# Attention, MLP and routed experts in one kernel: expert activations made already transposed, W1 loaded per slot, all W2 kept in SBUF

## The diff under test

`first` swaps the operands: 128 columns of W1 are stationary and the 128 rows of x move, so that the hidden values come out with the hidden index on the partitions, as the second layer wants them. `turn_h`, its two PSUM banks and its copies go. W1 (1.57 MB, both parts) is loaded anew for each slot into one of three buffers, two slots ahead, by ScalarE's queue; each of the eight W2 (1.57 MB) is loaded once and stays. The first W1 and W2 are loaded ahead of the last expert splits of phase 1. For room, buffers of phase 1 and the expert weights share one arena.
An expert's last block of rows is moved back so that it ends at the expert's last row; rows that it shares with the block before, or with the front pad, get a destination that is out of range. So only 128 pad rows ahead of each region are left, written at the program's beginning, and `pad_region` goes. TensorE runs 150 small matmuls (`warm_up`) before the stage. The loop becomes straight code for 26 slots, and the conditions for the last are nested.

```diff
 # GpSimd, ScalarE: pads, loads, activations
-            pool.wait_ge(endpad_out, 16 * NE)
...
-            def pad_region(e):
-
-                act.wait_ge(pad_tab_ready, 1)
-                row = act.value_load(pad_tab[0:1, e:e + 1], min_val=e * REG, max_val=e * REG + TOK - HALF)
-                act.dma_start(rows[bass.ds(row, HALF + 128), :].rearrange("(r p) n -> p r n", p=128),
-                              pad_rows[:, :].unsqueeze(1).to_broadcast([128, NC + 1, ROWW])
-                              ).then_inc(endpad_out, 16)
...
-            act.wait_ge(tab_ready, 1)
+            act.wait_ge(row_tab_ready, 1)
             act.wait_ge(scattered, UPD + 16 * NC * 2 * B)
...
+            def load_w1(n):
+
+                e = act.value_load(slot_tab[0:1, 4 * n + 2:4 * n + 3], min_val=0, max_val=NE - 1)
+                act.dma_start(w1_sb[n % 3], wsplit[bass.ds(e, 1)].rearrange("o p n -> (o p) n")[:, 0:2 * UNIT]
+                              ).then_inc(w1_in[n % 3], 16)
...
+            def h_high(n):
+                if n >= 2:
+                    act.wait_ge(slot_done, UP + n - 1)
                 for q in range(2):
...
+                    act.wait_ge(h2_ready, 2 * n + q + 1)
+                    act.activation(hth[:, n % 2, 512 * q:512 * (q + 1)], b_h2[q][:, :], ACT.Relu).then_inc(hh_done, 1)
+
+            def step(n):
+                if n + 1 < SLOTS:
+                    x_high(n + 1)
+                if n + 3 < TABLE:
+                    load_x(n + 3)
+                if n >= 1 and n + 2 < TABLE:
+                    load_w1(n + 2)
+                h_high(n)
...
 # SyncE
+            def load_w2(e):
+
+                for i in range(2):
+                    sp.wait_ge(split_out[i], UP + 16 * (2 * e + 2))
+                if e > 0:
+                    sp.wait_ge(w2_in, 16 * e)
+                sp.dma_start(arena[:, w2_at(e):w2_at(e) + 2 * UNIT], wsplit[e][:, 2 * UNIT:4 * UNIT]
+                             ).then_inc(w2_in, 16)
+
+            sp.dma_start(w1_sb[0], wsplit[0][:, 0:2 * UNIT]).then_inc(w1_in[0], 16)
+            load_w2(0)
             for j in range(FIRST_UNIT[2 * B - 1] // 2, 4 * NE - 1):
                 store_hu(j - 1)
                 load_hu(j + 1)
...
 # TensorE
+            warm_up(150)
             pe.wait_ge(tab_ready, 1)
...
+            def first(n):
+
+                at_second = None
+                pe.wait_ge(w1_in[n % 3], 16 * (n // 3 + 1))
+                pe.wait_ge(x2_done, n + 1)
+                w1 = w1_sb[n % 3]
                 for q in range(2):
...
+                    if n >= 1:
+                        pe.wait_ge(hl_done, 2 * n + q - 1)
+                    for f in range(4):
+                        at = b_h2[q][:, 128 * f:128 * (f + 1)]
+                        for k in range(KD):
+                            o, ks = k * FE + 128 * (4 * q + f), slice(k * 128, (k + 1) * 128)
+                            wh, wl = w1[:, o:o + 128], w1[:, UNIT + o:UNIT + o + 128]
+                            pe.matmul(at, wh, x2h[:, n % 2, ks], start=(k == 0), stop=False)
+                            pe.matmul(at, wh, x2l[:, n % 2, ks], start=False, stop=False)
+                            last = pe.matmul(at, wl, x2h[:, n % 2, ks], start=False, stop=(k == KD - 1))
+                        if n >= 1 and q == 0 and f == 1:
+                            at_second = second_at(n - 1)
                     last.then_inc(h2_ready, 1)
...
+            def step(n):
+                if n + 1 < SLOTS:
+                    turn(n + 1)
+                off = first(n)
+                if n >= 1:
+                    second(n - 1, off)
+
+            turn(0)
+            for n in range(MIN_RUN):
+                step(n)
...
+            def more(n):
...
+                with pe.If(run > n):
+                    step(n)
+                    more(n + 1)
+                with pe.If(run == n):
+                    second(n - 1, second_at(n - 1))
```

More of the change, by code:

```diff
@@ L80, in sem @@
             return ctx.enter_context(nc.semaphore(name))
-        rows = nc.dram_tensor("route_rows", [NE * REG + SPARE * 128, ROWW], F32, kind="Internal").ap()
+        rows = nc.dram_tensor("route_rows", [NE * REG + 128, ROWW], F32, kind="Internal").ap()
         wsplit = nc.dram_tensor("expert_split", [NE, 128, EW], F16, kind="Internal").ap()
@@ L100, in build @@
         pad_rows = sb("pad_rows", [128, ROWW], F32)
[L102 to L109, removed]
+        sizes = [4 * CW, 8 * CW, 2 * NC * DM, NC * DM, NC * DM, 2 * NC * NP * (C + 1), 4 * CW, 8 * DM]
+        edges = [PHASE1_AT + sum(sizes[:i]) for i in range(len(sizes) + 1)]
+        arena = sb("arena", [128, edges[-1] + 2 * UNIT], F16)
+        part = [arena[:, edges[i]:edges[i + 1]] for i in range(len(sizes))]
+        w_sb = part[0].bitcast(F32).rearrange("p (s n) -> p s n", s=2)
+        rk_sb = part[1].bitcast(F32).rearrange("p (s k n) -> p s k n", s=2, k=2)
+        v_sb = part[2].bitcast(F32).rearrange("p (c n) -> p c n", c=NC)
+        vh = part[3].rearrange("p (c n) -> p c n", c=NC)
+        vl = part[4].rearrange("p (c n) -> p c n", c=NC)
+        prod = part[5].bitcast(F32).rearrange("p (c a t) -> p c a t", c=NC, a=NP)
+        inv = part[6].bitcast(F32).rearrange("p (s n) -> p s n", s=2)
+        tok = part[7].bitcast(F32).rearrange("p (s k n) -> p s k n", s=2, k=2)
+        w1_sb = [arena[:, edges[-1]:edges[-1] + 2 * UNIT], arena[:, 0:2 * UNIT], arena[:, 2 * UNIT:4 * UNIT]]
+        w2_at = lambda e: W2_AT + W2_STEP * ((e + 4) % NE)
         pend = sb("pend", [128, NC, NP], F32)
@@ L174, in build @@
         wol = arena[:, o:o + NF * NW].rearrange("p (f n) -> p f n", f=NF)
[L177 to L188, removed]
+        tn = sb("tn", [128, NE], F32)
+        tn_i = sb("tn_i", [128, 2 * NE], I32)
+        t_one = sb("t_one", [128, NE], F32)
+        t_end = sb("t_end", [128, NE], F32)
+        t_step = sb("t_step", [128, NE], F32)
+        t_gap = sb("t_gap", [128, NE], F32)
+        t_first = sb("t_first", [128, 1], F32)
+        slot_no = sb("slot_no", [128, TABLE], F32)
+        t_a = sb("t_a", [128, TABLE, NE], F32)
+        t_b = sb("t_b", [128, TABLE, NE], F32)
+        t_row = sb("t_row", [128, TABLE], F32)
+        t_last = sb("t_last", [128, TABLE], F32)
+        t_exp = sb("t_exp", [128, TABLE], F32)
+        t_x = sb("t_x", [128, TABLE], F32)
+        seen = sb("seen", [128, TABLE], F32)
         slot_tab = sb("slot_tab", [1, 4 * TABLE], I32)
-        end_tab = sb("end_tab", [1, NE], I32)
         run_tab = sb("run_tab", [1, 1], I32)
-        pad_tab = sb("pad_tab", [1, NE], I32)
         gate_sb = sb("gate_sb", [128, 4], F32)
@@ L290, in build @@
         tab_ready = sem("tab_ready")
-        pad_tab_ready = sem("pad_tab_ready")
-        endpad_out = sem("endpad_out")
-        w_in_sem = sem("expert_in")
+        row_tab_ready = sem("row_tab_ready")
+        seen_done = sem("seen_done")
+        w1_in = [sem(f"w1_in{i}") for i in range(3)]
+        w2_in = sem("w2_in")
         x_in = [sem(f"x_in{i}") for i in range(4)]
@@ L408, in _ @@
             load_tok(0, 1, 2)
-            for i in range(3, SPARE):
-                sp.dma_start(rows[NE * REG + 128 * i:NE * REG + 128 * (i + 1), :], pad_rows[:, :]
-                             ).then_inc(pads_out, 16)
+            for i in range(3, NE + 1):
+                sp.dma_start(rows[REG * i:REG * i + 128, :], pad_rows[:, :]).then_inc(pads_out, 16)
             load_w(1, 0, 0)
@@ L464, in _ @@
                 store_hu(j)
[L466 to L469, removed]
-            sp.wait_ge(mm2_done, UP + 2 * B * NF)
[L471 to L480, removed]
+            for i in range(3):
+                sp.wait_ge(x_in[i], 16)
+            sp.wait_ge(w1_in[1], 16)
+            sp.wait_ge(khat_done, 6 * B)
+            sp.wait_ge(qt_done, 6 * B)
+            sp.wait_ge(vl_done, 6 * B)
+            sp.wait_ge(y_evac, UP + 6 * B)
+            for e in range(1, 4):
+                load_w2(e)
+            sp.wait_ge(mm2_done, UP + 2 * B * NF)
+            for e in range(4, NE):
+                load_w2(e)
         @block.gpsimd
@@ L490, in _ @@
             for i, raised in enumerate((scattered, out_done[0], out_done[1])):
-                pool.dma_start(rows[NE * REG + 128 * i:NE * REG + 128 * (i + 1), :], pad_rows[:, :]
-                               ).then_inc(raised, UPD)
+                pool.dma_start(rows[REG * i:REG * i + 128, :], pad_rows[:, :]).then_inc(raised, UPD)
             pool.memset(ident[:, :], 0.0)
@@ L656, in _, with out_rows, all_out @@
             body(B - 1, False, True)
-            pool.wait_ge(endpad_out, 16 * NE)
             for j in range(NC):
                 scatter(2 * B - 1, j)
-            def out_rows(m, par):
-                pool.wait_ge(yo_done, UP + 4 * m + par + 1)
+            def out_rows(n):
+                pool.wait_ge(yo_done, UP + n + 1)
                 pool.sem_inc(pool_went, 1)
                 pool.indirect_dma_start(out=out[:, :],
[L666 to L676, removed]
```

(256 more changed lines are left out.)

140 lines of the change are left out of this document (38 added, 102 removed).

## What the kernel has to compute

```python
def _moe2_ref(x, w_gate, w1, w2):          # x 3072 x 384, w1 8 x 384 x 1024, w2 8 x 1024 x 384
    logits = x @ w_gate
    expert_idx = np.argmax(logits, axis=1)
    ...
    gate_w = probs[np.arange(N), expert_idx]
    for e in range(E):
        mask = expert_idx == e
        if not mask.any():
            continue
        xe = x[mask]
        h = np.maximum(xe @ w1[e], 0.0)
        ye = h @ w2[e]
        out[mask] = gate_w[mask, None] * ye
```

## Baseline

| | us |
|---|---|
| median of 3 runs | 878.35 |
| lowest, highest | 877.84, 882.02 |
| the profiled execution | 879.08 |
| its span in the trace | 877.3 |
| TensorE busy in it | 773.6 (88%) |
| VectorE, ScalarE, GpSimd busy | 473.4, 400.0, 421.2 |
| mean granted clock of TensorE | 0.953 of full |

### Its profile

How to read it: one execution, slowest core, us unless ns; L and a number is a source line. 1 busy time by engine, 2 the same in 40 slices (tenths; PEclk the granted TensorE clock), 3 DMA queues, 4 the chain that set the end, 5 groups by cost and what they waited for, 6 DMA issues and landing times.

```text
span 877.3 us, 16558 instructions
## 1 busy us (share of the span) xinstructions
PE 773.6 (88%) x5687; PEld 474.8 (54%) x5688; DVE 473.4 (54%) x974; ACT 400.0 (46%) x752; POOL 421.2 (48%) x390
## 2 busy tenths in 40 slices
PE   5849999899999899999999967718999999999992
PEld 4426656566566566565666633304556565565551
DVE  7888667667577776687775132123333333333330
ACT  3454457466466566565666444302223223222220
POOL 7367477587596696786786544510101001001000
PEclk9989999999999999999999987868999999999997
DMA  9771373535535643654535235777244214524110
GB/s 346 277 270 46 136 269 137 192 114 200 210 118 179 234 167 106 239 194 143 192 107 181 95 139 182 280 284 280 85 177 171 55 36 175 195 50 169 43 38 14
DMA packets 42721, 143.15 MB, mean 163 GB/s; under 512 B 4864, under 2 KB 16928, under 8 KB 40864
## 3 DMA queue, kind: packets, MB, share of 16 engines
q1 hardware_dynamic: 30016, 119.19, 37.9%
q10 hardware_dynamic: 9120, 12.93, 5.4%
q0 software_dynamic: 3520, 10.17, 3.0%
HBM read 99.27 MB, written 43.78 MB: 163 GB/s over the span
## 4 chain that ended last, share of the span: by engine, by line
PE 61%; DVE 9%; DMA 8%; issue 8%; POOL 6%; ACT 3%; SPq 0%; ACTq 0%; POOLq 0%; DVEq 0%
PE bank L1547 5%; PE bank L1548 5%; PE bank L1549 5%; PE bank L1535 4%; PE bank L1536 4%; PE bank L1538 4%; PE bank L1671 4%; PE bank L1704 4%; PE bank L1706 4%; PE bank L1705 4%; PE bank L1673 4%; PE bank L1672 4%; DMA arena<-expert_split 4%; DMA arena<-w_exp_dram 3%; PE bank L1507 2%
## 5 line engine op out<-in xcount | busy, mean ns | idle before, releaser
L575 POOL TENSOR_TENSOR act_buf<-act_buf 128x384 f16<-128x384 f32 x128 | 123.4, 964 | 154.7 <-ACT act_buf L769 152.9
L1155 DVE SCALAR_TENSOR_TENSOR act_buf<-neg,slope,bank 128x384 f32<-128x384 f32 x128 | 78.0, 609 | 150.9 <-ACT neg L762 148.5
L665 POOL DMA_INDIRECT out_dram<-shared,dest x28 | 27.6, 984 | 261.8 <-DVE shared L1389 252.3
L1547 PE MATMUL bank<-arena,act_buf 128*128 128x392 f16 x384 | 130.6, 340 | 20.1 <-POOL act_buf L575 20.1
L1549 PE MATMUL bank<-arena,act_buf 128*128 128x392 f16 x384 | 130.4, 340 | 0.0
L1548 PE MATMUL bank<-arena,act_buf 128*128 128x392 f16 x384 | 130.4, 340 | 0.0
L1535 PE MATMUL bank<-xh,arena 128*128 128x384 f16 x384 | 127.6, 333 | 2.2 <-DVE act_buf L1155 2.0
L1536 PE MATMUL bank<-xl,arena 128*128 128x384 f16 x384 | 127.2, 332 | 0.0
L762 ACT ACTIVATE neg<-bank 128x384 f32<-128x384 f32 x128 | 62.3, 488 | 113.0 <-PE bank L1538 110.1
L569 POOL TENSOR_TENSOR arena<-arena 128x768 f16<-128x768 f32 x64 | 108.3, 1692 | 0.0
L1538 PE MATMUL bank<-xh,arena 128*128 128x384 f16 x384 | 83.8, 328 | 0.0
(11 more groups left out here) (163 smaller groups left out, 1556.3 us busy)
## 6 DMA issues: line engine op xcount, KB each, us to landing
arena<-w_exp_dram SPq DMA_DIRECT2D x32, 768.0 KB, 6.5
expert_split<-arena SPq DMA_DIRECT2D x32, 768.0 KB, 4.9
arena<-expert_split SPq DMA_DIRECT2D x8, 3072.0 KB
rk_sb<-rk_in_dram SPq DMA_DIRECT2D x24, 512.0 KB
tok<-rk_tok_dram SPq DMA_DIRECT2D x24, 384.0 KB
route_rows<-pad_rows ACTq DMA_DIRECT2D x8, 788.0 KB
w_sb<-w_dram SPq DMA_DIRECT2D x24, 256.0 KB
shared<-route_rows ACTq DMA_DIRECT2D x31, 197.0 KB, 2.9
```

The lines of the kernel that those rows point to most:

```text
L575: pool.tensor_tensor(gl[:, f % 4, :], gf[:, f % 4, :], gh[:, f % 4, :], ALU.subtract).then_inc(gl_done, 1)
L1547: pe.matmul(at, gh[:, f % 4, ts], woh[:, f, :], start=(f == 0), stop=False)
```

## Expected

The prediction took TensorE to set the expert stage's pace and summed 22 + 5 + 5 + 6 + 1 + 2 - 2 - 1 = 38 us saved, so 840 us, range 828 to 853 us.

## On the chip

The edit saved 4.2% of the run time.

| | before | after |
|---|---|---|
| median of the runs, us | 878.66 | 843.27 |
| lowest, highest | 877.84, 882.02 | 837.33, 844.21 |
| ratio of the times, 95% interval | | 0.9576 (0.9525 to 0.9627) |
| span of the profiled execution | 877.3 | 842.5 |
| TensorE busy | 773.6 | 761.5 |

The change saves 35 us; the two spans differ by 34.8 us. Phase 1 ends at the same time in both, so all of it lies in the expert stage. The four runs of the kernel after spread over 7 us, and the profiled one (844.21 us) is the slowest of them: a difference of a few microseconds between medians of the changed kernels says little without its trace.

The account below looks back on a forecast made before the run.

Parts of the forecast that it names:

- The slot falls from 9.01 to 8.2 us: Expert stage, steady slots: 16 turns removed, 72 small matmuls take 4.0 us against 3.9 us; 22 us saved over 28 slots.
- the feared way to 930 us: First layer: 128-column matmuls take 0.1 us, not 0.0556 us, weight load unhidden; 90 us more in all; slower given 0.05.
- Straight code in place of the loop removes 5 us of stalls: Expert stage loop: unrolled code should take away the stalls at the loop's edges, some 5 us.
- 6 us at the beginning from an earlier x and a full clock: Stage beginning: without eight pad writes x loads earlier, and TensorE stays at full clock instead of 0.53; 6 us saved.
- 1 us for the missing turns of the first slot: First slot of the expert stage: one turn less should save 1 us.
- Weight traffic charged with 2 us: Slots: W1 takes 4.2 us, with a W2 in the first eight slots 8.3 us, as long as a slot; 2 us lost.
- 5 us from nested conditions ahead of the last second layer: Before the last second layer: shallow nesting mostly removes the 6.5 us there, taken as 5 us saved.
- 2 us at the program's end: End of the program: it may be 2 us shorter.
- 1 us charged for loading the first W1 and W2 ahead of the last expert splits: End of phase 1: these loads go ahead of splits TensorE waits for; less the pads, 1 us lost.

## Review

### Why the prediction was right, and which terms were off

The forecast was 840 us in 828 to 853 us; 843.27 us was measured. It was right for the reason it gave, though it came so close because terms missed on both sides. The main cause of the outcome is that TensorE no longer turns the hidden rows: with the turned layout alone put back, the otherwise changed kernel took 860.8 us, 17.5 us more (19 us by the ratios to the kernel before of each batch). That is 20.5 us over 27 steps of 9.01 us in place of 8.25 us and 2.0 us at the first slot, less 4.8 us of waits for W2, which the longer slots hide: 17.7 us. All the other parts of the change together, with the turns kept, gave 18 us (860.8 against 878.7 us; 20 us against the 880.8 us of its own batch).

Point by point:

- **The slot falls from 9.01 to 8.2 us: right.** It measured 8.25 us. The step that carried it was to price a matmul of 128 columns by the turns of the same shape in the old trace, 16 in 0.89 us. The 72 matmuls started 0.055 us apart, with a weight load before each, so the feared way to 930 us, with 0.1 us for each of them, did not come. The Trainium skill, "TensorE: Matmul & The Clock Gate", section "Back-to-back issue gap", gives about 81 ns for such a stream of load and matmul pairs; this trace disagrees, and the measurement decides. An estimate by that page's figure: a slot 1.9 us longer and the gain 52 us smaller.
- **Straight code in place of the loop removes 5 us of stalls: right.** With the turns kept and the loop made straight, TensorE was busy for 200 of 200 us where it had been for 194.6 us; from the first layer of slot 1 to the end of slot 26 the stalls had added up to 7 us.
- **6 us at the beginning from an earlier x and a full clock: right in size, half wrong in its reason.** The prediction blamed the pad writes for the late x and expected the rest from the full clock. x came 4.5 us earlier. It had been late because the pad writes and the first expert's load filled the DMA engines together; put back one by one they left the distance from the last rank to x at 11 us, put back together they made it 16 us again, since the last scatter of rows then took 8.4 us to land in place of 3.0 us. The warm-up gave nothing that shows in the kernel's time: without it the kernel took 841.6 us, though the stretch from the first turn of x to the third is 0.5 us longer. Its matmuls end before x is there, and behind the two short pauses around the first turns (0.85 and 1.95 us) matmuls run at half pace anyway.
- **1 us for the missing turns of the first slot: too small.** The stretch from the first turn of x to slot 1's first layer is 4.8 us shorter. With the turns put back 2.0 us of it are gone: nothing had covered these turns and the copies around them (3.2 us passed between the two first layers before, 0.3 us after). Some 0.5 us more are the warm-up; what gave the other 2.3 us was not separated.
- **Weight traffic charged with 2 us: right in kind, too small.** This is the term that missed most. With W1 loaded only three times the kernel took 833.8 us, so loading it for every slot costs 9.5 us: 4.8 us of waits for W2 with their tail, and 4.9 us at the end (next point). I had compared 8.3 us of loads with 8.2 us of slot and called it even. The DMA engines were indeed full (380 GB/s from 585 to 660 us), but the seven W2 form a chain, each issued when the one before has landed and the first of them only at 594.2 us, and each took 8.1 to 11.2 us beside W1, longer than a slot of 8.25 us; TensorE waited twice. It did so because the program's second layer in slot n waits for the first n + 1 of the W2, whichever expert the slot has. If the input is that of the reference's seed 0, which gives the same 28 slots, slots 5 and 7 belong to the second and the third expert, and the sixth and eighth W2 that they waited for are first used in slots 20 and 27; a wait by expert should then take both waits away with the reloads kept, but no run tried it. The second error was to charge a wait at its own length. The wait of 2.04 us was followed by some ten matmuls 0.32 us apart in place of 0.16 us, and the slot was 3.9 us longer. (The other wait, 0.71 us, made its slot 0.9 us longer.) The Trainium skill, "DMA: Bandwidth & Descriptors", section "Issuing engines are not separate DMA queues", says that transfers of all queues share the same 16 engines and interleave; the landing times here agree (8.1 to 11.2 us beside W1, 6.2 to 8.8 us without it, and 4.2 us would do for 1.57 MB alone at 379 GB/s).
- **5 us from nested conditions ahead of the last second layer, 2 us at the program's end: too much.** 2.3 us and 0.1 us came. A gap of 4.2 us stayed, and because of it the last layer still ran at a granted clock of 0.63, 2.3 us longer than at 1.00. Both vanish when W1 is not reloaded (gap 1.6 us, clock 1.00). Why the reloads lengthen a gap in which TensorE waits for no data that the profile shows was not settled; the kernel before, with its chain of conditions, had 6.5 us there with the DMA engines 5% busy.
- **1 us charged for loading the first W1 and W2 ahead of the last expert splits: none seen.** The last rank of phase 1 came at 575.0 us before and 575.1 us after. Single traces of kernels that differ in pads and first loads lie between 572 and 578 us, but so does one with an unchanged phase 1 (573.2 us), so the share of either part is open.

The terms added up to 38 us against 34.8 us in the spans. About this much stands behind the difference: the beginning and slot 0 gave 2.3 us more than forecast (9.3 against 7 us), the end of the loop's stalls 2 us more, and the charge for phase 1 (1 us) did not come; the end gave 4.6 us less, the waits for W2 cost 2.8 us more, and the shorter slots gave 20.5 in place of 22 us.

### What to carry to other kernels

Look in the old trace for an instruction of the new shape and price the new code by the distance of its starts, not by its duration. When an operand swap removes a step from TensorE and pays with DMA, compare not only bytes per slot but the order of the loads: a chain of transfers in which each waits for the last runs late as soon as others share the engines, even if the bytes would just fit. Ask also which of the loads a wait is for: here it asked for weights that, by the reference's input, were not used until much later. And charge a TensorE wait like the one of 2.0 us here with the slow matmuls behind it.

### What the runs showed of the hardware that was not expected

- A pause of 2.04 us on TensorE, after 51 us of work without one (589.3 to 640.6 us), was followed by the low clock. Busy time by stretch in the kernel after, for the pause and what follows:

```profile
640.50:642.60 2.10, 0.08 (x2) 0.00 (x0) 0.69 (x1) 0.60 (x1) 0.00 (x0) 1.00 1.00 355
642.60:646.80 4.20, 4.18 (x17) 2.10 (x18) 0.00 (x0) 0.00 (x0) 0.00 (x0) 0.62 1.04 440
```

  The granted clock is 1.00 in the pause and 0.62 (most of it at 1.2 GHz, not 2.4) in the 4.2 us of matmuls behind it. A later pause of 0.71 us had no such tail: its slot took 9.1 us, 0.9 us more than a steady one. Nor had one of 1.6 us ahead of the last second layer in the kernel that loads W1 three times (clock 1.00 behind it).
- A matmul of 128 moving columns with its own weight load takes 0.055 us, as little as a turn of the same shape (0.0556 us). That is 0.43 ns a column, where the wide matmuls before took 0.422 ns: the load adds next to nothing.
- 150 matmuls up to 0.85 us ahead of the first turns were worth 0.5 us: the first turns ran at full pace (0.52 us for three records, 0.87 us without the warm-up), and behind the next pause, of 1.95 us, the matmuls were 0.107 us apart in place of 0.055 us.
